# A linear attention and two mixture layers: a new order of an expert's chunks and of the opening, five low parts on GpSimd, and a 64-byte pad

**Profile.** How to read it: one execution, slowest core, us unless ns; L and a number is a source line. 1 busy time by engine, 2 the same in 40 slices (tenths; PEclk the granted TensorE clock), 3 DMA queues, 4 the chain that set the end, 5 groups by cost and what they waited for, 6 DMA issues and landing times.

```text
span 741.8 us, 11654 instructions
## 1 busy us (share of the span) xinstructions
PE 726.3 (98%) x4372; PEld 658.4 (89%) x4372; DVE 368.3 (50%) x887; ACT 280.5 (38%) x473; POOL 241.4 (33%) x216
## 2 busy tenths in 40 slices
PE   6999999999999999999999999999999999999996
PEld 5798899999899989999999989999988988988984
DVE  6656534553466545664365338723873533533521
ACT  3757652113344344443311141433324434423432
POOL 3568641222333333242232122252015321411212
PEclk7999999999999999999999999999999999999998
DMA  9991049940111121111100002321106451342231
GB/s 234 282 323 41 17 115 28 270 108 1 44 49 49 49 49 44 48 49 33 43 1 1 1 24 76 114 76 46 44 2 219 147 182 61 125 170 94 69 127 49
DMA packets 51015, 64.97 MB, mean 88 GB/s; under 512 B 12692, under 2 KB 39320, under 8 KB 50840
## 3 DMA queue, kind: packets, MB, share of 16 engines
q1 hardware_dynamic: 46808, 54.87, 28.5%
q0 software_dynamic: 4160, 9.48, 4.1%
HBM read 49.33 MB, written 15.00 MB: 87 GB/s over the span
## 4 chain that ended last, share of the span: by engine, by line
PE 94%; DVE 3%; issue 1%; DMA 1%; ACT 1%; SPq 0%; POOL 0%; DVEq 0%; ACTq 0%; POOLq 0%
PE val_ps L1246 9%; PE val_ps L1248 9%; PE val_ps L1247 9%; PE gate_ps L1246 8%; PE gate_ps L1248 8%; PE gate_ps L1247 8%; PE acc_ps L1353 7%; PE acc_ps L1355 7%; PE acc_ps L1354 7%; PE acc_ps L1475 4%; PE acc_ps L1477 4%; PE acc_ps L1476 4%; PE attn_ps L1282 1%; PE rank_ps L1311 1%; PE misc_ps L1311 1%
## 5 line engine op out<-in xcount | busy, mean ns | idle before, releaser
L669 POOL TENSOR_TENSOR h_lo<-h_act,h_hi 128x384 fp32r<-128x384 f32 x72 | 87.3, 1212 | 258.0 <-ACT h_hi L836 258.0
L1117 DVE TENSOR_TENSOR h_act<-val_ps,h_act 128x384 f32<-128x384 f32 x71 | 39.6, 557 | 168.5 <-PE val_ps L1248 166.3
L836 ACT ACTIVATE h_hi<-h_act 128x384 fp32r<-128x384 f32 x72 | 37.8, 525 | 224.2 <-DVE h_act L1117 224.1
L1050 DVE SCALAR_TENSOR_TENSOR product_buf<-row_buf,wr_all 128x512 bf16<-128x512 f32 x144 | 108.9, 793 | 0.2
L1246 PE MATMUL val_ps<-x_hi,wv_hi 128*128 128x384 f32 x280 | 96.1, 343 | 0.0
L1248 PE MATMUL val_ps<-x_hi,wv_lo 128*128 128x384 f32 x280 | 94.2, 336 | 0.0
L1246 PE MATMUL gate_ps<-x_hi,wg_hi 128*128 128x384 f32 x276 | 94.0, 341 | 0.0
L1247 PE MATMUL val_ps<-x_lo,wv_hi 128*128 128x384 f32 x280 | 94.0, 336 | 0.0
L1248 PE MATMUL gate_ps<-x_hi,wg_lo 128*128 128x384 f32 x276 | 92.7, 336 | 0.0
L1247 PE MATMUL gate_ps<-x_lo,wg_hi 128*128 128x384 f32 x276 | 92.5, 335 | 0.0
L1353 PE MATMUL acc_ps<-wo_hi,h_hi 128*128 128x512 f32 x216 | 88.9, 411 | 0.0
(11 more groups left out here) (262 smaller groups left out, 1496.5 us busy)
## 6 DMA issues: line engine op xcount, KB each, us to landing
w_raw<-in_moe_w SPq DMA_DIRECT2D x36, 512.0 KB, 5.0
moe_rows<-row_buf SPq DMA_DIRECT2D x18, 256.0 KB, 2.3
out_rows<-zeros SPq DMA_DIRECT2D x1, 4608.0 KB, 24.3
v_buf<-in_v SPq DMA_DIRECT2D x28, 144.0 KB, 4.2
k_buf<-in_k SPq DMA_DIRECT2D x13, 288.0 KB, 3.3
wg_raw<-in_moe_w_gate SPq DMA_DIRECT2D x6, 512.0 KB, 11.8
wv_raw<-in_moe_w_val SPq DMA_DIRECT2D x6, 512.0 KB, 12.3
wo_raw<-in_moe_w_out SPq DMA_DIRECT2D x6, 512.0 KB, 12.7
```

The source lines that it names most:

```text
L669: pool.tensor_tensor(h_lo[:, s, :], h_act[:, s, :], h_hi[:, s, :].bitcast(F32), ALU.subtract).then_inc(h_lo_set, 1)
L836: act.activation(h_hi[:, s, :], h_act[:, s, :], ACT.Copy).then_inc(h_hi_set, 1)
L1050: dve.scalar_tensor_tensor(out=product_buf[:, x % 2, :], in0=row_buf[:, g, :], scalar=1.0, in1=wr_all[:, e, :], op0=ALU.mult, op1=ALU.mult ...
L1117: dve.tensor_tensor(h_act[:, s, :], val_bank(u, f)[:, 0:T], h_act[:, s, :], ALU.mult).then_inc(gated, 1)
```

**Starting point.**

| what | value |
|---|---|
| times of three executions | 744.62, 741.82, 744.52 us, median 744.52 |
| profiled execution: time / span | 743.41 / 741.8 us |
| TensorE products busy | 726.3 us (98%) |
| TensorE weight loads busy | 658.4 us (89%) |
| VectorE / ScalarE / GpSimd busy | 368.3 / 280.5 / 241.4 us |
| mean granted TensorE clock | 0.99 |
| moved by DMA | 64.97 MB |
| chain that ended last | PE 94%, DVE 3%, DMA 1%, ACT 1% |

**Reference program.**

```python
def _attn_ref(q, k, v):                     # 4 x 8 heads, 576 tokens, head width 64
    q_s = exp(q - max(q, axis=-1)); q_s = q_s / (sum(q_s, axis=-1) + 1e-09)
    k_s = exp(k - max(k, axis=2));  k_s = k_s / (sum(k_s, axis=2) + 1e-09)
    kv = np.einsum('bhsd,bhse->bhde', k_s, v)
    return np.einsum('bhsd,bhde->bhse', q_s, kv)

def _moe_ref(x, w_gate, w_val, w_out):      # 2304 tokens, 512 -> 1536 -> 512
    gate = 1.0 / (1.0 + np.exp(-(x @ w_gate)))
    return (gate * (x @ w_val)) @ w_out

def _moe2_ref(x, w_gate, w1, w2, capacity): # 8 experts, capacity 576, 512 -> 1024 -> 512
    logits = x @ w_gate
    expert_idx = np.argmax(logits, axis=1)
    probs = softmax(logits)
    gate_w = probs[np.arange(N), expert_idx]
    # the first `capacity` tokens of each expert are gathered into disp[e], the others give zero rows
    h = np.maximum(np.einsum('ecd,edf->ecf', disp, w1), 0.0)
    y = np.einsum('ecf,efd->ecd', h, w2)
    # out[i] = gate_w[i] * y[expert_idx[i], pos[i]]
```

**Patch.** The four orders of the opening are new; all five weight pieces that are split in the opening now have their low part made by GpSimd, with a semaphore of their own for the gate pieces; the addition of the small constant for q's norm in the first batch is written as a `scalar_tensor_tensor` with the same value; an expert's chunks run in the order 0, 1, 2, 4, 3, so that a full chunk stands at the head of the loop, with the next expert's transposes after its fifth to eighth step; and 64 bytes a partition are left free after `xd_hi`.

```diff
@@ -147,6 +147,8 @@
         xd_hi = sb("xd_hi", [P, KC, SLOTS], F32R)
         pad = sb("pad_kqv", [P, 2 * J * DH + 4 * (QJ + RJ) * DH + 2 * J * (DH + 1) - KC * SLOTS])
+        pad = sb("pad_128", [P, 16])
         with ExitStack() as act_in:
             pad = sb("pad_h", [P, H_SLOTS, T], F32, act_in)
             h_act = sb("h_act", [P, H_SLOTS, T], F32, act_in)
@@ -241,7 +243,7 @@
         rest_loaded, rest_maxed, rest_shifted, rest_exped = (sem(x) for x in ("rest_loaded", "rest_maxed", "rest_shifted", "rest_exped"))
         rest_step, rest_normed, rest_turned, rest_ready = (sem(x) for x in ("rest_step", "rest_normed", "rest_turned", "rest_ready"))
         raw_loaded = [sem(f"raw_loaded{i}") for i in range(3 * WP)]
-        piece_hi, wg_lo_set, wv_lo_set, wo_lo_set = sem("piece_hi"), sem("wg_lo_set"), sem("wv_lo_set"), sem("wo_lo_set")
+        piece_hi, wg_lo_early, wg_lo_set, wv_lo_set, wo_lo_set = sem("piece_hi"), sem("wg_lo_early"), sem("wg_lo_set"), sem("wv_lo_set"), sem("wo_lo_set")
         x_summed, x_hi_set, x_lo_set = sem("x_summed"), sem("x_hi_set"), sem("x_lo_set")
         gate_summed, val_summed = sem("gate_summed"), sem("val_summed")
         gate_opened, gated = sem("gate_opened"), sem("gated")
@@ -274,10 +276,10 @@
         def order(text):
             return [(word[0],) + tuple(int(n) for n in word[1:].split(".")) for word in text.split()]
-        FIRST_DVE = order("H0 M0 H1 A0 M1 A1 B0 M2 Q0 B1 H2 C0 Q1 A2 B2 H3 C1 M3 Q2 A3 X0 W0 C2 B3 X1 Q3 X2 C3 W2 X3")
-        FIRST_ACT = order("E0 K0 E1 E2 K1 W0 C0 D0 W1 K2 X0 C1 D1 W2 E3 X1 C2 D2 K3 W3 X2 D3 C3 W4 X3 S0")
-        FIRST_POOL = order("M0 M1 M2 Q0 Q1 W1 M3 Q2 Q3 W3 W4")
-        FIRST_PE = order("A0 Z1 A1 B0 Z1 B1 Z3 C0 Z2 A2 D0 B2 C1 X0 A3 D1 C2 X1 B3 D2 U0.0 U3.0 U1.0 X2 C3 D3 U2.0 U2.1 U2.2 U1.1 X3 "
+        FIRST_DVE = order("H0 M0 A0 H1 M1 B0 A1 Q0 B1 H2 M2 C0 Q1 A2 B2 C1 H3 M3 Q2 A3 X0 C2 B3 X1 Q3 X2 C3 X3")
+        FIRST_ACT = order("E0 K0 E1 K1 W0 C0 E2 D0 W1 K2 C1 X0 D1 W2 E3 X1 C2 D2 K3 W3 X2 D3 C3 W4 X3 S0")
+        FIRST_POOL = order("M0 M1 Q0 M2 Q1 W0 M3 W1 Q2 W2 Q3 W3 W4")
+        FIRST_PE = order("A0 Z2 B0 Z3 A1 Z2 B1 Z5 C0 Z3 A2 D0 B2 C1 X0 A3 D1 Z5 C2 X1 B3 Z3 D2 U0.0 U3.0 U1.0 X2 C3 D3 U2.0 U2.1 U2.2 U1.1 X3 "
                          "U1.2 U0.1 U0.2 U1.3 U0.3 U2.3 U4.0 U4.1 U3.1 U3.2 U3.3 U4.2 U4.3")
         AT_START = 5
@@ -418,6 +420,14 @@
         def read_by(b):
             return (S * (b + 1) - 1) // T
+        RESULTS = tuple(range(YC - 2)) + (YC - 1, YC - 2)
+        SEAM = RESULTS[-1]
+        def y_bank(c):
+            return y_ps[RESULTS.index(c) % 2]
         def is_first(t):
@@ -674,10 +684,10 @@
             def split_piece(n):
                 raw, hi, lo, _ = piece(n)
-                if PIECES[n][0] != "gate":
+                if n < EARLY or PIECES[n][0] != "gate":
+                    done = wg_lo_early if PIECES[n][0] == "gate" else wv_lo_set if PIECES[n][0] == "val" else wo_lo_set
                     pool.wait_ge(piece_hi, n + 1)
-                    pool.tensor_tensor(lo, raw, hi.bitcast(F32), ALU.subtract).then_inc(
-                        wv_lo_set if PIECES[n][0] == "val" else wo_lo_set, 1)
+                    pool.tensor_tensor(lo, raw, hi.bitcast(F32), ALU.subtract).then_inc(done, 1)
             for kind, p in FIRST_POOL:
                 if kind == "W":
@@ -722,7 +732,7 @@
                     pool.wait_ge(filled, 16)
                     pool.wait_ge(slots_fetched[s], 16 * i + 16)
                 gather()
-                for c in range(YC):
+                for c in RESULTS:
                     scatter(i, c)
                 for c in range(YC):
                     pool.wait_ge(filled, 16)
@@ -872,8 +882,8 @@
             def result(t, c):
                 n = chunk_rows(c)
-                act.wait_ge(y_summed, YC * t + c + 1)
-                ps, gates = y_ps[c % 2], out_slots[:, c, 1:2].bitcast(F32)
+                act.wait_ge(y_summed, YC * t + RESULTS.index(c) + 1)
+                ps, gates = y_bank(c), out_slots[:, c, 1:2].bitcast(F32)
                 if n == P:
                     act.activation(y_row[:, c, :], ps[:, :], ACT.Copy, scale=gates).then_inc(y_set[c], 16)
                 else:
@@ -908,24 +918,24 @@
                 if k == CHOSEN + 1:
                     logits_exp(LAST)
             act.wait_ge(first_places, 16 * (YC + 1))
-            result(0, 0)
-            result(0, 1)
+            result(0, RESULTS[0])
+            result(0, RESULTS[1])
             act.wait_ge(list_ready, 2)
             n = act.value_load(n_more[0:1, 0:1], min_val=1, max_val=E)
             high(1, "w1", 0), high(1, "w1", 1)
-            result(0, 2)
+            result(0, RESULTS[2])
             high(1, "w1", 2), high(1, "w1", 3)
-            result(0, 3)
+            result(0, RESULTS[3])
             with act.Fori(0, n) as i:
                 for k in range(KC):
                     rows_high(i + 1, k)
-                result(i, YC - 1)
+                result(i, SEAM)
                 hidden(i + 1)
                 act.wait_ge(places_fetched, 16 * (YC + 1) * i + 16 * (YC + 1))
-                for c in range(YC - 1):
+                for j, c in enumerate(RESULTS[:-1]):
                     result(i + 1, c)
-                    high(i + 2, "w1", c)
-            result(n, YC - 1)
+                    high(i + 2, "w1", j)
+            result(n, SEAM)
         @block.vector
@@ -999,7 +1009,11 @@
                     dve.wait_ge(q_exped, n + 1)
                     dve.tensor_reduce(stat, qv, AX_X, ALU.add).then_inc(q_step, 1)
                     dve.wait_ge(q_step, 3 * n + 1)
-                    dve.tensor_scalar(stat, stat, EPS, None, ALU.add).then_inc(q_step, 1)
+                    if b:
+                        dve.tensor_scalar(stat, stat, EPS, None, ALU.add).then_inc(q_step, 1)
+                    else:
+                        dve.scalar_tensor_tensor(out=stat, in0=stat, scalar=EPS, in1=stat, op0=ALU.add, op1=ALU.max).then_inc(q_step, 1)
                     dve.wait_ge(q_step, 3 * n + 2)
                     dve.reciprocal(stat, stat).then_inc(q_step, 1)
                 if kind in ("Rmax", "Rsum"):
@@ -1159,7 +1173,7 @@
                 c = YC - 1
                 dve.wait_ge(y_parted, t + 1)
-                dve.scalar_tensor_tensor(out=y_row[0:REST, c, :], in0=y_ps[c % 2][0:REST, :], scalar=out_slots[0:REST, c, 1:2].bitcast(F32),
+                dve.scalar_tensor_tensor(out=y_row[0:REST, c, :], in0=y_bank(c)[0:REST, :], scalar=out_slots[0:REST, c, 1:2].bitcast(F32),
                                          in1=y_row[0:REST, c, :], op0=ALU.mult, op1=ALU.add).then_inc(y_set[c], 16)
             def listed():
@@ -1225,14 +1239,15 @@
             n = dve.value_load(n_more[0:1, 0:1], min_val=1, max_val=E)
             for j in range(PIECES2):
                 low(1, "w1", j)
+            last_result(0)
             with dve.Fori(0, n) as i:
                 for k in range(KC):
                     rows_low(i + 1, k)
-                last_result(i)
                 hidden(i + 1)
-                for j in range(PIECES2):
+                for j in range(PIECES2 - 1):
                     low(i + 2, "w1", j)
-            last_result(n)
+                last_result(i + 1)
+                low(i + 2, "w1", PIECES2 - 1)
         @block.tensor
@@ -1314,7 +1329,7 @@
             def opening(n, c):
                 kind, f, ps = OPENING[n]
-                hi, lo, lo_set, done = (wg_hi, wg_lo, wg_lo_set, gate_summed) if kind == "gate" else (wv_hi, wv_lo, wv_lo_set, val_summed)
+                hi, lo, lo_set, done = (wg_hi, wg_lo, wg_lo_early, gate_summed) if kind == "gate" else (wv_hi, wv_lo, wv_lo_set, val_summed)
                 m, cols = f // 2, slice(P * (f % 2), P * (f % 2) + P)
                 pe.wait_ge(x_lo_set, c + 1)
                 pe.wait_ge(lo_set, m + 1)
@@ -1390,7 +1405,8 @@
                     n = FC * u + f
                     if u or f >= 3:
                         if u == 0:
-                            pe.wait_ge(wg_lo_set, f // 2 + 1)
+                            pe.wait_ge(*((wg_lo_set, f // 2 - 1) if f >= 4 else (wg_lo_early, f // 2 + 1)))
                         if n:
                             pe.wait_ge(gate_opened, n if n > 3 else 1)
@@ -1462,10 +1478,10 @@
             def result(t, c, between=None):
                 n = chunk_rows(c)
-                slots, ps = slice(P * c, P * c + n), y_ps[c % 2]
-
-                if c >= 2:
-                    pe.wait_ge(y_set[c - 2], 16 * t + 16)
+                slots, ps, at = slice(P * c, P * c + n), y_bank(c), RESULTS.index(c)
+                if at >= 2:
+                    pe.wait_ge(y_set[RESULTS[at - 2]], 16 * t + 16)
                 pe.wait_ge(h1_lo_set, UNITS * t + (FC2 if P * c + n <= HALF else UNITS))
                 for f in range(FC2):
@@ -1524,16 +1540,16 @@
                     rank_sums(LAST)
             result(0, 0)
             result(0, 1, lambda f: counts() if f == 0 else None)
```

(10 more changed lines are left out.)

**Predicted.** TensorE was taken to bound the kernel (726.3 of 741.8 us busy); opening 1.1, seams 0.5 and tail 0.7 us sum to 2.3 us less, from about 744 to 741.8 us, range 739.6 to 744.4 us.

**Effect.** Run time stayed within half a per cent, down by 0.28%.

The changed kernel took 741.03 us (median of 10 executions, 739.37 to 741.55) beside 743.77 us for the kernel before (10 executions on the same chip): ratio 0.9972, 95% interval 0.9964 to 0.9981, so 2.1 us less by the ratio, with 1.4 to 2.7 in its interval (the two medians stand 2.7 us apart, at its edge). The profiled executions have spans of 741.8 and 740.0 us.

What follows compares the result with a forecast made beforehand.

Steps and rivals of the forecast that it cites:

- The opening: Up to the first product of the first weights: it starts at about 23.1 us, limited by GpSimd; 1.1 us less.
- Upstream: Earlier in the opening: VectorE's 1.17 us idle for a transfer of q and its slow addition go from VectorE.
- The contention: VectorE's addition on 6 numbers a row, 2.01 us beside GpSimd's low part: about 1.6 us is contention, which the change removes.
- The forecast's way to the slower side: Opening: GpSimd's extra low parts and VectorE's 2 us additions start first products 2 us later; 746 us; over 0.5% slower 0.05.
- The seams: Between experts: a full chunk gives room for a transpose standing 0.3 us behind; three seams, at most 0.9, counted 0.5 us.
- The tail: Last chunk at the kernel's end: needs ScalarE alone, without VectorE's 0.75 us (0.87 with hand-over); counted 0.7 us less.
- The pad: The 64 bytes move only buffers that no limiting engine streams; counted at nothing.

**Why the prediction came out where it did.**

The main cause of the measured outcome is the new order of an expert's chunks: with it alone the kernel took 0.9985 of the time before (1.1 us less; the whole change 2.1 us less), and in its trace an expert takes 0.4 us less and the tail 0.55 us less. From the first gated value of the first layer (about 34 us) to the end, the two traces with this order and without the pad have 706.09 us and the three with neither 707.31 to 707.46, so the order gives 1.3 us; the 64-byte pad gives 0.2 to 0.3 more. The new opening gives nothing by the times (alone it measured 1.0006) and nothing by the average of four traces each. The rest of the measured 2.1 us, about 0.5, is not explained: the change without its pad measured 0.9973, although the order and the opening alone multiply to 0.9991.

**The sum held.** 2.3 us less was forecast (741.8 us), 2.1 was measured by the ratio (741.03 us against 743.77). But that is in part luck, because the terms' errors cancel: the largest term, 1.1 us for the opening, did not come, and what stood in its place were more at the seams than was counted, a pad counted at nothing, and a part that no trace accounts for.

**The opening: missed.** In the kernel before, the first product of the first weights waited for a low part on VectorE. The forecast let the first product of the first weights start at 23.1 us instead of 24.2, because GpSimd's chain would be the next limit, and counted 1.1 us. GpSimd's chain did come out nearly as read: the third q product ended at 22.70 us (22.4 forecast). But the transposes that need it started at 23.96 and the first product at 24.21. TensorE takes its instructions in order, and the new order puts two groups of fillers ahead of those transposes, of 1.86 us (at the half clock) and 0.83 us. The failing step is the one that let the third q product and its transposes alone set the first product at about 23.1: it followed the operands and left out what the new list puts in TensorE's own queue. With those two groups of fillers left out of the changed kernel the first product came at 23.58 and the time did not change (0.9979 beside 0.9972), since the half clock then lasted to about 24.9 us instead of 20.9: the first gated value stood at 34.03 and 34.04 us. So in these two profiles the fillers cost and give back the same 0.6 us.

One part of the opening did get shorter: from the first product to the first gated value it is 10.12 us before and 9.83 after, and 0.27 of these 0.29 us lie at one place, the fourth pair's key sums, which start 2.67 us behind the first product before and 2.40 after. In the kernel before, the reciprocal of the third pair's key sums stood behind VectorE's 1.69 us low part and ended at 24.54 us; ScalarE waited 0.60 us for it, so its exponential of the fourth pair's k ended at 26.80 and TensorE's key sums started at 26.90. After, with the low part on GpSimd, that exponential ended at 26.05 and no longer held them. This is read from the traces; the low part was not moved alone. It did not show in the time, because the first product itself came later: at 24.00 to 24.33 us in the four traces of the new opening with all its fillers and at 23.39 to 24.23 in the four of the old one, of which the profile before is the latest. The opening alone measured 1.0006 (0.9995 to 1.0017).

**Upstream the opening did not get shorter either.** VectorE had its first key-sum step and second norm done earlier, but ScalarE's order has the high part of the first gate piece ahead of the key sums' scaling, and that waited 2.26 us for its transfer, to 14.32 us; TensorE then stood 1.74 us. In the kernel before the same two instructions started at 14.24 and 15.31 us. This is read from the two traces; it was not tried with another order.

**The contention: the reading was right, what removes it was not.** VectorE's addition of the small constant to q's norm, 2.01 us beside a GpSimd subtraction, was indeed kept out by it: it ended 0.03 us behind it. But the addition written as a `scalar_tensor_tensor`, in the kernel before and with nothing else changed, took 1.63 us beside the subtraction and ended with it; the cost went away in the change because the addition now runs ahead of the value piece's subtraction. It takes 0.43 us there, again up to the end of a GpSimd product. The Trainium skill says in "SBUF — State Buffer", in the section on SBUF's two separate sides, that a GpSimd operation and a VectorE operation that runs in a two-port mode, or has two SBUF inputs while GpSimd's reads SBUF, take a shared port pair as an exclusive lock: whoever starts first holds it for the whole instruction. The trace agrees for the new form, which has two SBUF inputs (1.63 us); the old form has one and waited too (2.01 us), and the trace does not say in which mode it ran. The forecast's way to the slower side, that the additions for the key sums run into the low parts at 2 us each, did not happen: one started at 22.75 us, 0.08 us after a subtraction of 2.37 us had begun, and took 0.15.

**The seams: right in mechanism, one seam wrong, 0.2 us too small.** The forecast was that a stall of 0.3 us ahead of the next expert's transposes goes away at three seams between experts, 0.5 us in all and at most 0.9. The stretch of two experts got 0.7 us shorter in the changed kernel (0.8 with the order alone), and 0.1 more came in the last expert. The stall (0.3 us before, none after) stood at two of the three seams only; at the first there was none, and the stretch across it became 0.12 us longer (53.82 and 53.94 us), for a reason that was not looked for. About 0.15 us an expert lies in the units: VectorE's low part of a second-matrix piece came 0.14 us earlier against the expert's start, so the low part of a unit behind it came earlier too, and TensorE no longer waited for that one.

**The tail: right in mechanism, 0.13 us too large.** With a full chunk last, VectorE's step goes from the end of the kernel; 0.7 us was counted, 0.57 measured. VectorE's step with its hand-over was 0.87 us; 0.3 us came back in small parts. GpSimd's scatter instruction took 0.98 instead of 0.92 us for 128 instead of 64 rows, the time from its end to the end of the span was 3.34 instead of 3.17 us, and ScalarE started 0.07 us later behind the last product. From the result's last step to the scatter instruction it is 1.08 us in both.

**The pad: missed, a small size.** The 64 bytes a partition were counted at nothing: alone they changed no measurable time (0.9999), but two tiles took 0.17 us less (172.26 to 172.31 us in the four traces that have them, 172.44 to 172.48 in the five that lack them). Which access gains was not found.

**What to carry to other kernels.**

Before a gain is counted at a wait, read the in-order list of the engine that waits: what stands in it ahead of the instruction that is set free, fillers too, is the next limit. Where an engine is 98% busy, look at the short serial hand-overs at the very end and at loop heads, which gave most of the 1.3 us here; choose the last chunk so that one engine finishes it. One profile of an opening is worth about 0.4 us either way (first product at 23.39 to 24.23 us in four kernels with the same opening): a gain in it needs several traces of each side, and elsewhere stretches between two marks behind it say more than absolute times.

**What the runs showed of the hardware.**

The granted clock in the opening differs between kernels whose opening is the same. These are the stretches of the kernel before, and then of the kernel with the chunks' order alone:

```profile
10.50:14.00 3.50, 2.94 (x32) 2.53 (x32) 3.01 (x7) 1.58 (x4) 1.66 (x2) 0.50 1.06 262
14.00:17.40 3.40, 2.98 (x31) 2.42 (x33) 2.66 (x9) 2.60 (x5) 0.83 (x1) 0.50 1.12 275
```

```profile
10.50:14.00 3.50, 2.19 (x34) 1.96 (x33) 3.19 (x9) 1.45 (x4) 1.66 (x2) 1.00 1.06 272
14.00:17.40 3.40, 2.50 (x35) 2.07 (x34) 2.72 (x7) 2.35 (x6) 0.83 (x1) 0.64 1.13 272
```

The columns are the stretch, its length, the busy time of TensorE's products and weight loads, VectorE, ScalarE and GpSimd, the granted clock, the DMA share and GB/s. TensorE did the same work at 1.2 GHz (0.50) in the one, and in the other at 2.4 GHz up to 14.0 us and in part behind it (0.64), and the first product came at 24.23 and 23.58 us. The Trainium skill says in "TensorE: Matmul & The Clock Gate", in the section "What's actually happening", that the half clock is the default state and activity releases it, and that how much is run at the half clock varies from run to run; on the variation these traces agree (0.50 and 1.00 between 10.5 and 14.0 us). With the fillers of the changed kernel the clock stayed full to 17.4 us in its profile, and after TensorE's wait of 1.74 us it was 0.53 between 17.4 and 21.0.

A VectorE addition of 6 numbers a row that started during a GpSimd subtraction or product ended with it in both its forms (2.01 and 1.63 us beside a subtraction, 0.43 beside a product, 0.17 us undisturbed), while one of a single number a row took its 0.15 us in the middle of a subtraction.
